# Banded attention by pairs of steps: 192 score columns, full-precision scores in 64x64 tiles, three transposes a step

### What does this kernel compute?

```python
scores = scale * np.matmul(q, k.transpose(0, 1, 3, 2))
is_global = pos[None, :] < int(n_global)                 # n_global = 8
is_local = (rel >= 0) & (rel < int(n_local))             # n_local = 96
keep = is_global | is_local
scores = scores + bias[None, :, :, :]
scores = np.where(keep, scores, -1000000000.0)
scores = scores - np.max(scores, axis=-1, keepdims=True)
a = np.exp(scores)
a = a / (np.sum(a, axis=-1, keepdims=True) + 1e-09)
return np.matmul(a, v).astype(np.float32)
...
x = _moe_ref(x=x, **moe_kwargs)       # one of 8 experts for each token, or none
return _moe2_ref(x=x, **moe2_kwargs)  # gate, value and output products
```

### What was edited?

- Each head and tile has 192 score columns: 128 for the tile's own keys, 64 more for the last 32 keys of the tile before and the first 32 of the sequence. The lower 64 queries have no use for 64 of the own keys; these columns take 64 more keys of the tile before.
- Scores are single f32 products in 64x64 tiles (64 dimensions by 64 queries, for each of two heads), straight from the loaded tile. The splits on GpSimd and VectorE are gone, and so are the buffers of high and low parts.
- The two heads' blocks of 64 outer columns stand side by side, so three transposes serve a step. Their values are laid out on the host with zeros for the other head's place.
- The order of work is by rounds of two steps: values of round n-2, scores of n+1, transposes of n-1. Scores, exponentials and transposed blocks have 4 buffers (2 before), loaded tiles 8 (5 before).
- Copies of the row transposes move from ScalarE to VectorE, one copy of the output serves a round, and GpSimd's weight splits and scatters stand together at a batch's start. A load of queries and keys is 320 KB, one of values 1152 KB.

```diff
-    RAWS = 5
-    KW = 2 * P
+    WIN = P + 2 * GLOB
+    RAWS = 8
+    RING = 4
...
-            def scores(b, g):
...
-                pe.wait_ge(q_lo, m + 1)
-                pe.wait_ge(k_lo, m + 1)
...
-                        ins = three(sp_bank[s % 4][t][:, lo:hi], qh[pr % 2][half, own], ql[pr % 2][half, own],
-                                    kh[pr % 2][half, keys], kl[pr % 2][half, keys], True, True)
-                    ins.then_inc(s_done, 1)
+            def scores(n):
+
+                pe.wait_ge(raw_in[n % RAWS], 16 * (n // RAWS + 1))
+                if n >= 2:
+                    pe.wait_ge(low_done, 2 * n - 2)
+                now, was = raw[n % RAWS], raw[(n - 1) % RAWS]
+                for j in range(2):
+                    s = 2 * n + j
+                    keys = now[:, PAIRQ + j * WIN:PAIRQ + (j + 1) * WIN]
+                    keys_before = now[:, PAIRQ:PAIRQ + WIN] if j else was[:, PAIRQ + WIN:PAIRQ + 2 * WIN]
+                    for half in (1, 0):
+                        for t in range(2):
+                            dst, mine = score_of(s, t)[HALVES[half], :], keys[HALVES[t], :]
+                            own = now[HALVES[t], j * P + half * HD2:j * P + (half + 1) * HD2]
...
+                            ins = pe.matmul(dst, own, mine, start=True, stop=True)
...
+                    if s % NQ:
+                        for t in range(2):
+                            at = own_columns(t).start
+                            ins = pe.matmul(score_of(s, t)[HALVES[0], P:WIN] if t else score_of(s, t)[HALVES[0], HD2:P],
+                                            now[HALVES[t], j * P:j * P + HD2],
+                                            keys_before[HALVES[t], at + GLOB:at + PREV], start=True, stop=True)
...
-                for t in range(2):
-                    for w in range(1 if s1 % NQ == 0 else 0, 2):
-                        ins = pe.transpose(pt_bank[s1 % 2][:, (2 * t + w) * P:(2 * t + w + 1) * P],
-                                           prob[s1 % 2][:, t, w * P:(w + 1) * P], ident[:])
+                        ins = pe.transpose(pt_bank[s % 2][:, t * P:(t + 1) * P], prob[s % RING][:, t, own_columns(t)], ident[:])
+                    if s % NQ:
+                        ins = pe.transpose(pt_bank[s % 2][:, 2 * P:3 * P],
+                                           prob[s % RING][:].rearrange("p t c -> p (t c)")[:, P:2 * P], ident[:])
...
+            def values(n, beside=None):
+                pe.wait_ge(ptev_done, 2 * n + 2)
...
+                for j in range(2):
+                    qi, pT = 2 * (n % 3) + j, probT[(2 * n + j) % RING]
                     if qi:
                         for rows in HALVES:
+                            pe.matmul(o_bank[rows, j * P:(j + 1) * P], pT[:, 2, rows], value_b_of(n, qi),
+                                      start=True, stop=True)
+                    for t in range(2):
+                        cols = slice(j * P + t * HD, j * P + (t + 1) * HD)
+                        for half, rows in enumerate(HALVES):
+                            ins = pe.matmul(o_bank[rows, cols], pT[:, t, rows], value_a(n, t, half, qi),
+                                            start=(qi == 0), stop=True, skip_group_check=qi > 0)
...
-                for s in range(STEPS):
+                for g in range(ROUNDS):
+                    n = ROUNDS * b + g
...
+                    if n >= 2:
+                        values(n - 2, beside)
+                    if n + 1 < ALL:
+                        scores(n + 1)
+                    if n < 2:
+                        keep_busy(24)
+                    if n:
+                        prob_transposes(n - 1)
+                    if b and g < NQ:
+                        row_transposes(b, g, x_number(b, g))
```

ScalarE's order in a round is now the exponentials of round n, then the copies of the transposed blocks of n-1:

```diff
+                    exp_of(2 * n)
+                    exp_of(2 * n + 1)
...
+                        pt_evac(2 * n - 2)
+                        pt_evac(2 * n - 1)
```

More of the change, by code:

```diff
@@ L177, in build @@
         att = place(SMALL + 2 * UNIT)
[L178 to L181, removed]
         vs = [None, None]
-        for i in (1, 0):
-            vs[i] = att(f"vs{i}", [P, 2, 2, NQ, HD], f32)
+        vs[1] = att("vs1", [P, 3 * 2 * NQ * HD], f32)
         raw = [att(f"raw{i}", [P, PAIRQ + PAIRK], f32) for i in range(RAWS)]
-        score = [att(f"score{i}", [P, 2, KW], f32) for i in range(2)]
-        prob = [att(f"prob{i}", [P, 2, KW], f32) for i in range(2)]
-        probT = [att(f"probT{i}", [P, 2, 2, P], f32, end=SHARED) for i in range(2)]
+        vs[0] = att("vs0", [P, 3 * 2 * NQ * HD], f32)
+        score = [att(f"score{i}", [P, 2, WIN], f32) for i in range(RING)]
+        prob = [att(f"prob{i}", [P, 2, WIN], f32) for i in range(RING)]
+        probT = [att(f"probT{i}", [P, 3, P], f32, end=SHARED) for i in range(RING)]
         shared = place(SHARED)
@@ L440, in batches, with score_of, columns, own_columns @@
                 body(b)
[L442 to L455, removed]
+        def score_of(s, t):
+            return banks[2 * (s // 2 % 2) + t][:, s % 2 * WIN:s % 2 * WIN + WIN]
+        def columns(s, t):
+            return slice(0, WIN) if s % NQ else own_columns(t)
+        def own_columns(t):
+            return slice(HD2 * t, HD2 * t + P)
+        def value_a(n, t, half, qi):
+            at = ((2 * t + half) * NQ + qi) * HD
+            return vs[n // 3 % 2][:, at:at + HD]
+        def value_b_of(n, qi):
+            at = 4 * NQ * HD + qi * P
+            return vs[n // 3 % 2][:, at:at + P]
         def x_parts(sb, q, k):
@@ L546, in body @@
             def body(b):
[L547 to L554, removed]
+                for g in range(ROUNDS):
+                    n = ROUNDS * b + g
+                    if RAWS <= n + RAWS - 1 < ALL:
+                        load_qk(n + RAWS - 1)
+                    if n % 3 == 1 and 1 <= n // 3 < NB * NPAIR - 1:
+                        load_v(n // 3 + 1)
+                    if b == 1 and n % 3 == 2:
+                        load_w(0, 4 + g // 3, 4 + g // 3)
                 par = b % 2
                 for t in range(NQ):
-                    sp.wait_ge(oev_done, STEPS * b + STEPS - NQ + t + 1)
+                    sp.wait_ge(oev_done, ROUNDS * (b + 1) - 3 + t // 2 + 1)
                     with sp.If(is_wide > 0):
@@ L775, in body @@
             def body(b):
[L776 to L790, removed]
+                if b in (0, 2):
+                    for j in range(4):
+                        split0(2 * b + j)
+                if b:
+                    rows_past(b)
+                    rows(b)
+                    scatter(b, range(NQ))
             batches(pool, body)
@@ L972, in _, with lowest_of @@
             dve.wait_ge(const_ready, 1)
[L973 to L980, removed]
+            def lowest_of(s):
+                pr = s // NQ % NPAIR
+                if s % 2 == 0:
+                    dve.wait_ge(s_done, 4 * (s // 2 + 1))
+                if s >= RING:
+                    dve.wait_ge(exp_done, s - RING + 1)
+                if s < NPAIR * NQ and s % NQ == 0:
+                    dve.wait_ge(bias_done, pr + 1)
                 for t in range(2):
                     h = 2 * pr + t
-                    bias = bias_0[:, h, :] if qi == 0 else bias_win[:, h, :]
-                    ins = dve.tensor_tensor_reduce(out=score[s % 2][:, t, lo:hi], in0=sp_bank[s % 4][t][:, lo:hi],
-                                                   in1=bias, scale=-HD ** -0.5, scalar=3e38, op0=ALU.add, op1=ALU.min,
-                                                   accum_out=lowest[:, s % 2, t:t + 1])
+                    bias = bias_0[:, h, :] if s % NQ == 0 else bias_win[:, h, :]
+                    ins = dve.tensor_tensor_reduce(out=score[s % RING][:, t, columns(s, t)],
+                                                   in0=score_of(s, t)[:, columns(s, t)], in1=bias, scale=-HD ** -0.5,
+                                                   scalar=3e38, op0=ALU.add, op1=ALU.min,
+                                                   accum_out=lowest[:, s % RING, t:t + 1])
                 ins.then_inc(low_done, 1)
             def take_logits(b, parts=parts_beside):
-                dve.wait_ge(logit_done, NQ * b)
+                dve.wait_ge(logit_done, 2 * NQ * b)
                 dve.tensor_copy(logit[:, :, 0:NE + 1], parts[0][:, :, 0:NE + 1]).then_inc(logits_taken, 1)
@@ new lines, in body @@
+            def body(b):
+                for g in range(ROUNDS):
+                    n = ROUNDS * b + g
+                    if n >= 2:
+                        guard_sums(n - 2)
+                    if b and 1 <= g <= NQ:
+                        rows_evac(b, g - 1, x_number(b, g - 1))
+                    if n >= 2:
+                        turn_sums(n - 2)
+                        beside = {CHOOSE: take_logits, RANK: take_ranks}.get(g) if b else None
+                        o_evac(n - 2, beside and (lambda: beside(b)))
+                    if b and g == CHOOSE:
```

(146 more changed lines are left out.)

236 lines of the change are left out of this document (91 added, 145 removed).

### Where does the old version spend its time?

How to read it: one execution, slowest core, us unless ns; L and a number is a source line. 1 busy time by engine, 2 the same in 40 slices (tenths; PEclk the granted TensorE clock), 3 DMA queues, 4 the chain that set the end, 5 groups by cost and what they waited for, 6 DMA issues and landing times.

```text
span 1046.2 us, 19824 instructions
## 1 busy us (share of the span) xinstructions
PE 995.4 (95%) x6906; PEld 842.7 (81%) x6907; DVE 691.2 (66%) x1626; ACT 528.0 (50%) x1112; POOL 283.4 (27%) x362
## 2 busy tenths in 40 slices
PE   7889798897799999999899999999999999999998
PEld 7678676786788999997788888888888888888887
DVE  4877778576555553645976777766677776666653
ACT  2768676682444442533544455544445554444443
POOL 6663675554011111120122210012221001222100
PEclk9989988899899999999999999999999999999999
DMA  5436644637857662744311123451212342110242
GB/s 209 174 123 220 224 152 149 216 128 289 289 186 264 224 232 81 260 166 157 113 49 61 61 70 113 125 173 44 61 61 65 117 124 93 45 61 21 71 141 91
DMA packets 60058, 143.97 MB, mean 138 GB/s; under 512 B 5952, under 2 KB 12096, under 8 KB 59968
## 3 DMA queue, kind: packets, MB, share of 16 engines
q1 hardware_dynamic: 53872, 121.71, 35.2%
q0 software_dynamic: 6096, 21.10, 5.7%
HBM read 114.39 MB, written 28.40 MB: 136 GB/s over the span
## 4 chain that ended last, share of the span: by engine, by line
PE 79%; DVE 6%; DMA 5%; issue 4%; POOL 3%; SPq 1%; ACT 1%; POOLq 0%; DVEq 0%; ACTq 0%
PE bank L2016 31%; PE bank L1750 13%; PE bank L1752 13%; PE bank L1751 13%; DMA raw<-in_qk_dram 3%; PE bank L1780 2%; PE bank L1800 2%; DVE score L984 1%; PE bank L1803 1%; PE bank L1818 1%; PE bank L1744 1%; DVE rsum L1068 1%; DMA wraw<-in_w_dram 1%; PE bank L1812 1%; SPq L579 1%
## 5 line engine op out<-in xcount | busy, mean ns | idle before, releaser
L2016 PE MATMUL bank<-xh,ws_h 128*128 128x512 f32 x490 | 191.1, 390 | 1.6 <-ACT p L1673 1.6
L2016 PE MATMUL bank<-xh,ws_l 128*128 128x512 f32 x490 | 190.9, 390 | 0.0
L2016 PE MATMUL bank<-xl,ws_h 128*128 128x512 f32 x490 | 190.9, 389 | 0.0
L850 POOL TENSOR_TENSOR p<-p,p 128x512 f32<-128x512 f32 x35 | 46.3, 1323 | 391.6 <-DVE p L1362 391.6
L1750 PE MATMUL bank<-woh,hh 128*128 128x512 f32 x288 | 113.0, 393 | 0.0
L1752 PE MATMUL bank<-woh,hl 128*128 128x512 f32 x288 | 112.3, 390 | 0.0
L1751 PE MATMUL bank<-wol,hh 128*128 128x512 f32 x288 | 112.2, 390 | 0.0
L1469 ACT ACTIVATE prob<-score,lowest 128x256 f32<-128x256 f32 (+1 forms) x192 | 92.2, 483 | 34.2 <-DVE lowest L984 34.1
L2016 PEld LDWEIGHTS bank<-xh,ws_h 128*128 128x128 f32 x490 | 92.0, 188 | 21.4 <-ACT p L1673 2.1
L2016 PEld LDWEIGHTS bank<-xh,ws_l 128*128 128x128 f32 x490 | 92.0, 188 | 19.1
L2016 PEld LDWEIGHTS bank<-xl,ws_h 128*128 128x128 f32 x490 | 92.0, 188 | 19.0
(11 more groups left out here) (278 smaller groups left out, 2356.7 us busy)
## 6 DMA issues: line engine op xcount, KB each, us to landing
wraw<-in_w_dram SPq DMA_DIRECT2D x64, 512.0 KB, 5.0
graw<-in_w_gated_dram SPq DMA_DIRECT2D x36, 512.0 KB, 3.6
woraw<-in_w_out_dram SPq DMA_DIRECT2D x72, 256.0 KB, 2.6
raw<-in_qk_dram SPq DMA_DIRECT2D x48, 288.0 KB, 5.5
vs<-in_own_prev_dram SPq DMA_DIRECT2D x16, 768.0 KB, 4.5
mixed<-xs SPq DMA_DIRECT2D x12, 512.0 KB, 4.4
xq<-mixed SPq DMA_DIRECT2D x12, 512.0 KB, 6.2
out_dram<-ostage SPq DMA_DIRECT2D x22, 256.0 KB, 2.0
```

Of the source, the lines that this page charges most:

```text
L850: pool.tensor_tensor(p7[:], p7[:], p1[:], ALU.add).then_inc(u3_done, 1)
L2016: ins = pe.matmul(bank, w[:, a + k], x[:, q, k], start=(first and k == 0 and i == 0), stop=(k == 1 and i == 2), skip_group_check=not first)
```

### What were the times without the change?

| what | kernel before |
|---|---|
| median of 3 runs | 1046.57 us |
| the profiled execution: its own time, its span | 1047.79 us, 1046.2 us |
| busy over the span | PE 95%, DVE 66%, ACT 50%, GpSimd 27% |
| chain that ended last | PE 79%, DVE 6%, DMA 5%, issue 4%, GpSimd 3% |
| of it, loads of queries and keys (`raw`) | 3% |
| of it, `rsum` (VectorE, 128x2) | 1% |
| loads of queries and keys | 48 of 288 KB, 5.5 us each |
| loads of values | 16 of 768 KB, 4.5 us each |

### What was expected?

It took attention's rounds as bound by TensorE's work together with the load, split, score path and GpSimd's interference with VectorE. From 1046.6 us, some 24 saved in 48 rounds less about 3 for the start gave about 1025, range 1007 to 1046.

### Faster or slower?

Change in run time: -3.8%.

The changed kernel takes 1007.07 us (median of 4 runs, 1005.03 to 1009.67) against 1046.3 us before, 39.2 us less: a ratio of 0.9623, 95% interval 0.9589 to 0.9657. The forecast was 1025 us, with a range from 1007 to 1046; the time lies at its fast edge.

The account below looks back on a forecast made before the run.

Parts of the forecast that it names:

- the term for TensorE: TensorE's work in attention: scores, transposes and values together change by between -0.3 and +0.7 us for two steps.
- Scores of two steps: Full-precision score products on TensorE: estimated 2.0 us, or 1.0 us if four 64x64 tiles run together, against 0.98 before.
- The transposes' 0.3 us: TensorE's transposes in attention: one less a step saves 0.15 us, 0.3 us for two steps.
- ScalarE's copies lose a quarter of their columns: ScalarE in attention: exponentials and copies shrink by a quarter of their columns; no time was given.
- The round's length of 3.9 us: Attention's two-step round: 3.9 us expected against 4.4, so 48 rounds save some 24 us.
- The split path: Query and key loads, split by GpSimd before scores start: 3% of the chain, some 31 us, leaves the chain.
- a tiny VectorE operation: A small VectorE operation to which the profile page before the change gives 1% of the chain.
- GpSimd's interference with VectorE: GpSimd's disturbance of VectorE in attention, claimed to be won back with the split path; no separate size.
- The new wait: Each attention round: TensorE stands before values for a copy of the transposes, 0.59 us before and less now, plus hand-over.
- The start: Before attention's rounds: 16 more filler products and larger first loads make the start longer, costing about 3 us.
- The way to end slower: Attention: scores only two tiles at a time, clock falling in copy waits; rounds of 4.9 us, about 1070 us; slower 0.13.

### Why was the prediction right in direction and wrong in its main term?

**The main causes.** The change saves 39.2 us (1046.3 to 1007.07 us) by two parts of nearly equal size. Narrower scores, with one transpose less a step, bring some 20 us: the changed kernel with 256 score columns, four transposes and 512-column copies took 1027.44 us. Scores as one f32 product straight from the loaded tile, without the splits on GpSimd and VectorE, bring 18.3 us: the kernel before with this part alone took 1027.96 us. The order by rounds brings nothing clear of the noise: with the same widths and no splits in both, the order by steps took 1027.96 us and the order by rounds 1027.44 us. The expert and gated layers kept their time, as forecast (808.8 us from the end of attention before, 810.3 us after).

The forecast put 24 us less on the rounds and 3 us more on the start. The trace shows 50.4 us less from the first transposes of attention to the last, and 8.1 us more before the first. Of the 50.4 us, 23.6 come with the scores from the loaded tile, 4.9 with the order by rounds and 21.9 with the columns (one profiled execution of each kernel). So what the forecast missed, 1025 against 1007.07 us, is about what the columns bring.

**The step that failed** is the term for TensorE: that its work would change by between -0.3 and +0.7 us for two steps, so that the columns would bring nothing on the average. The runs show -0.43 us for the columns (20.4 us over 48 rounds). Three sizes in it were off:
- Scores of two steps were put at 1.0 to 2.0 us against 0.98 before; they take 0.83 to the start of the next work, where the kernel before has 0.91 by the same count. Four 64x64 tiles run together, by 3.7 columns a ns against 2.0 in the values, which have two. At 256 columns the same tiles take 1.02 us, so the narrower window wins 0.19 us.
- The transposes' 0.3 us was about right (0.22 in the round that was compared).
- That ScalarE's copies lose a quarter of their columns was noted but got no price. The last copy of a round stands between transposes and values, where TensorE waits for it, and brings another 0.10 us with the hand-over.

The round's length of 3.9 us was never a sum of the terms, either: it was set between them, and that its 24 us come near the 23.6 of the scores from the loaded tile is luck. The rounds measured were 3.22 us on the average without row work (3.27, 3.39, 3.01) and 3.69 with it (3.47, 3.74, 3.86).

**The split path was right as a cause, but it ended elsewhere.** The prediction had loads that GpSimd must split before scores start (3% of the chain, some 31 us), and a tiny VectorE operation (1%). Taking the splits out of the kernel before gave 18.3 us, or 23.6 us between first and last transposes: of 14 rounds longer than 4.6 us two were left, and the clock over attention went from 0.90 to 0.99. Putting the splits back as mere toll cost 8 to 10.5 us there and 8.3 us in the changed kernel. But the scores were not what waited. In the kernel before TensorE's values waited 22.0 us, in 30 waits, for VectorE's copy of the output, which stands in VectorE's order behind the tiny operation and its own part of the split; no wait of the scores for a split is in the trace. And in the changed kernel it made no difference whether scores waited for the splits (1015.34 us) or not (1017.03 us). GpSimd's interference with VectorE, which the prediction named, is seen as well: of the tiny operation's 96 executions (`rsum`) 24 took longer than 0.4 us in the kernel before (its median is 0.165), and 4 without the splits. What it costs by itself stays open, and so do the 8 to 10 us between the kernel before and the one with f32 scores and the splits as a toll.

**The new wait came, and cost nothing net.** TensorE stands about 0.6 us in each round without row work until ScalarE has copied the transposed blocks. With equal widths and no splits this shows as 3.70 us a round (3.73, 3.93, 3.44) against 3.38 (3.33, 3.56, 3.26) in the order by steps. But the order by steps had rounds of 6.53 and 5.47 us, and the order by rounds none over 4.6, so that from the first transposes to the last the order by rounds is still 4.9 us shorter. It gives 4.1 us of this back before its first transposes, and the two kernels end within 1 us of each other.

**The start** was put at 3 us more, and it is 8.1: the first transposes stand at 31.5 us after and at 23.4 before. 4.3 us of it come with the kernel that has only f32 scores from the loaded tile (27.7), the rest with the order by rounds (31.8 with the widths of before). The first scores start at 15.34 us instead of 10.89, and TensorE does 136 records of filler products before the first transposes, where it did 104; what holds the first scores back was not taken apart.

**The way to end slower** asked for scores two tiles at a time and for a clock that falls in the waits for copies. Neither came: 3.7 columns a ns in the scores, and a granted clock of 1.00 from 31 to 192 us, although TensorE stood for 21 of these 161 us. In the kernel before, TensorE's stands came in rounds of 5 to 7.5 us, and the clock over attention was 0.90.

### What carries over to other kernels?

Follow one round of a loop from the first work to the same work again, and price every piece that stands in it, also the copy on another engine: here 0.19 us of scores, 0.22 of transposes and 0.10 of a copy add up to half of the gain, while the reordering, the more visible part of the diff, won 4.9 us in the rounds and lost 4.1 at the start. Look also at what stands before the first round: 50.4 us were won in the rounds, and 8.1 lost there. When operands must be prepared by other engines first, try the slower product that needs no preparation: one f32 product in four 64x64 tiles took little longer than three products of rounded halves (1.03 against 0.91 us for two steps), and without the preparation the kernel was 18.3 us faster. When a load is on the chain, follow it to the instruction that really waits: here it went over GpSimd and VectorE to the values and not to the scores. Test the parts of a large change one at a time before saying which one paid.

### What did the runs show of the hardware that was not expected?

Single f32 products of 64 rows by 64 columns ran at 3.7 record columns a ns in the scores, nearly twice the 2.0 of the 128x64 value products beside them. A VectorE operation on 4 columns per partition took 2.14 us beside a GpSimd operation of 2.36 us, 13 times its median of 0.167 us; in the kernel before 24 of 96 such operations took longer than 0.4 us. And a regular stand of TensorE of about 0.6 us in rounds of 3.2 us left the granted clock at 1.00 through 161 us, while the irregular, longer rounds of the kernel before went with 0.90.
